# Fillers before attention, routing reordered, an early gather of zeros, and more fillers behind the transposed row numbers

**Profiler page.** How to read it: one execution, slowest core, us unless ns; L and a number is a source line. 1 busy time by engine, 2 the same in 40 slices (tenths; PEclk the granted TensorE clock), 3 DMA queues, 4 the chain that set the end, 5 groups by cost and what they waited for, 6 DMA issues and landing times.

```text
span 800.6 us, 14741 instructions
## 1 busy us (share of the span) xinstructions
PE 781.9 (98%) x5244; PEld 709.3 (89%) x5245; DVE 527.2 (66%) x922; ACT 379.3 (47%) x720; POOL 143.4 (18%) x209
## 2 busy tenths in 40 slices
PE   5999999899999999999999999999999999999998
PEld 4899987699999999998888888888888888888898
DVE  6788887757454543647878888666766765676542
ACT  4777774546444454535444445332443443344232
POOL 5544441413324123100000001000200100010021
PEclk9999999799999999999999999999999999999999
DMA  9777761664533442531111111101210210120011
GB/s 217 183 206 199 199 210 53 158 200 168 187 119 117 157 143 93 198 116 31 53 39 41 41 40 61 57 21 40 79 33 27 66 55 20 40 80 20 0 40 40
DMA packets 60094, 77.02 MB, mean 96 GB/s; under 512 B 12785, under 2 KB 49678, under 8 KB 58894
## 3 DMA queue, kind: packets, MB, share of 16 engines
q1 hardware_dynamic: 55694, 65.37, 27.3%
q0 software_dynamic: 4352, 11.04, 4.4%
HBM read 66.92 MB, written 9.48 MB: 95 GB/s over the span
## 4 chain that ended last, share of the span: by engine, by line
PE 95%; ACT 2%; issue 1%; DVE 1%; DMA 1%; POOL 0%; ACTq 0%; DVEq 0%
PE sums L1184 9%; PE high_banks L1184 9%; PE sums L1125 9%; PE low_banks L1114 7%; PE scores L1114 7%; PE scores L1178 6%; PE scores L1177 6%; PE scores L1174 6%; PE low_banks L1174 5%; PE low_banks L1178 5%; PE low_banks L1177 5%; PE high_banks L1125 4%; PE scores L952 4%; PE sums L968 3%; PE high_banks L941 3%; PE sums L959 2%
## 5 line engine op out<-in xcount | busy, mean ns | idle before, releaser
L658 POOL DMA_INDIRECT out<-out_sb,placed x24 | 25.0, 1042 | 444.2 <-ACT out_sb L872 438.3
L861 ACT ACTIVATE part<-scores 128x512 f32<-128x512 f32 x72 | 43.0, 598 | 129.1 <-DVE part L1661 86.0
L1548 DVE TENSOR_TENSOR wab_lo<-wab_raw,wab_hi 128x640 fp32r<-128x640 f32 x72 | 59.0, 820 | 11.9 <-ACT wab_hi L793 11.9
L867 ACT ACTIVATE h_hi<-held 128x512 fp32r<-128x512 f32 x72 | 43.3, 626 | 48.1 <-DVE held L1657 36.3
L1670 DVE TENSOR_TENSOR h_lo<-held,h_hi 128x512 fp32r<-128x512 f32 x72 | 49.1, 685 | 18.6 <-ACT h_hi L867 18.6
L1532 DVE SCALAR_TENSOR_TENSOR h_lo<-low_banks,h_hi 128x432 fp32r<-128x432 f32 x32 | 19.3, 605 | 54.8 <-ACT h_hi L780 54.6
L793 ACT ACTIVATE wab_hi<-wab_raw 128x640 fp32r<-128x640 f32 x72 | 52.6, 732 | 1.9 <-DVE wab_raw L1543 1.9
L1174 PE MATMUL low_banks<-direct_hi,wab_hi 128*128 128x512 f32 x132 | 51.4, 390 | 0.4 <-DVE mixed_lo L1573 0.4
L1178 PE MATMUL low_banks<-direct_hi,wab_lo 128*128 128x512 f32 x132 | 51.7, 391 | 0.0
L1177 PE MATMUL low_banks<-yT_lo,wab_hi 128*128 128x512 f32 x132 | 51.6, 391 | 0.0
L861 ACT ACTIVATE part<-low_banks 128x512 f32<-128x512 f32 x36 | 21.5, 597 | 60.0 <-DVE part L1661 38.3
(11 more groups left out here) (264 smaller groups left out, 2187.7 us busy)
## 6 DMA issues: line engine op xcount, KB each, us to landing
wab_raw<-in_wab SPq DMA_DIRECT2D x36, 384.0 KB, 3.6
w_raw<-in_w SPq DMA_DIRECT2D x8, 1536.0 KB, 6.5
w_raw<-in_w SPq DMA_DIRECT2D x32, 384.0 KB, 4.5
tok<-in_tok SPq DMA_DIRECT2D x48, 192.0 KB, 3.2
qk_all<-in_chan SPq DMA_DIRECT2D x48, 192.0 KB, 3.3
xd<-xst SPq DMA_DIRECT2D x24, 192.0 KB, 1.9
wout_raw<-in_wout SPq DMA_DIRECT2D x1, 1536.0 KB, 6.5
wout_raw<-in_wout SPq DMA_DIRECT2D x1, 768.0 KB, 4.4
```

Of the source, the lines that this page charges most:

```text
L861: act.activation(to[:, :], of[:, :], ACT.Copy).then_inc(kept, 1)
L867: act.activation(h2_hi[h2_at(s)][:, :], held[home[order[s]]][:, :], ACT.Copy).then_inc(h2h, 1)
L1548: dve.tensor_tensor(wab_lo[n % 2][:, blocks, :], wab_raw[n % 2][:, 6 * part:6 * part + 5, :], wab_hi[n % 2][:, blocks, :].bitcast(fp32), A ...
```

**Timings so far.**

| what | value |
|---|---|
| median of three runs | 802.78 us (802.0 to 802.84) |
| profiled execution, its own time | 801.86 us |
| span of the profile | 800.6 us |
| TensorE busy | 781.9 us, 98% of the span |
| VectorE, ScalarE, GpSimd busy | 66%, 47%, 18% |
| TensorE busy in 0 to 5, 5 to 10, 10 to 15, 15 to 20 us | 0.35, 2.07, 4.05, 5.00 us |
| TensorE busy in 140 to 145, 145 to 150, 150 to 155 us | 3.92, 2.53, 4.76 us |
| granted clock in the same three stretches | 0.61, 0.50, 0.87 |
| DMA share in 5 to 10, 10 to 15, 15 to 20, 20 to 25 us | 1.08, 1.07, 1.08, 0.78 |
| first TensorE product that waits for input data | 4.65 us |
| square root of the norms on ScalarE: table load, then the operation | from 138.83 us, 1.28 us and 0.22 us |
| VectorE's `hit` and `in_block` operations ahead of `in_low` | 0.76 us and 0.76 us |

**Task.**

```python
# causal gated linear attention, B=4 H=8 S=768 D=48
for t in range(S):
    state = f[:, :, t, :, None] * state + k_t (outer) v_t      # f = sigmoid(f_logit)
    y[:, :, t] = q_t @ state
x = y.transpose(0, 2, 1, 3).reshape(3072, 384)
# mixture of experts, top 1 of E=8, hidden 1024
logits = normalized(x) @ normalized(expert_emb).T / tau
expert_idx = argmax(logits); gate_w = softmax(logits)[expert_idx]
for e in range(8):
    out[expert_idx == e] = gate_w * (relu(x @ w1[e]) @ w2[e])
# second feed forward, hidden 1536
return ((out @ w_a) * (out @ w_b)) @ w_out
```

**Patch.** GpSimd sets `ones` first, and TensorE runs seven fillers on it before any input has come, and eight more behind the exponents of each of the first two tiles. In the routing, `hit` goes, the row number is multiplied in by VectorE's `in_low` operation (and, for ScalarE's eight tiles, in `in_block`, behind the fourth `in_low`), VectorE makes 16 tiles of `in_low` and ScalarE eight, and ScalarE makes them ahead of the square root and its table load. GpSimd gathers row 0 of x (zeros) once, before it waits for the list. Behind the transposed row numbers stand eight fillers, not three. The third tile is transposed ahead of the wait for the groups' sizes, `group` waits for one low part and all high parts, and the first block of `up` takes the products with low parts of x last.

```diff
--- before.py
+++ after.py
@@ -53,7 +53,7 @@
     RING = LATE
     MIDDLE = TOKENS // 2
     EARLY = TILES - B + 1
-    BY_DVE = 17
+    BY_DVE = 16
     assert 2 + C <= FULL
     assert C == 6 and KM == 3 and wab_in.shape[1] == C * F2
 
@@ -86,6 +86,7 @@
     column = sb("column", [P, P], f16)
     block_start = sb("block_start", [P, TILES])
     row_no = sb("row_no", [P, TILES], f16)
+    row_f = sb("row_f", [P, TILES])
     token = sb("token", [P, TILES], i32)
     place_row = sb("place_row", [P, TILES], i32)
     pairs = sb("pairs", [P, TILES, 2])
@@ -177,7 +178,6 @@
     cursor[0] = yT_at
     in_low = sb("in_low", [P, TILES, P], f16)
     in_block = sb("in_block", [P, TILES, TILES], f16)
-    hit = sb("hit", [P, TILES, TILES], f16)
     for name, shape in dict(norm=[P, TILES], inv=[P, TILES], m=[P, TILES], d=[P, TILES, E],
                             first=[P, TILES, E], r=[P, TILES], oh=[P, E, TILES],
                             z=[P, TILES, E], v=[P, E, TILES], v2=[P, E, TILES],
@@ -308,7 +308,7 @@
     xz2 = bank[6][:, 0:HP * (2 * D + E)].rearrange("p (a n) -> p a n", a=HP)
     last_xz = xz, xz2, xz, bank[2][:, 0:HP * (2 * D + E)].rearrange("p (a n) -> p a n", a=HP)
     STATES = B + TILES - (B - 1)
-    FOR_PE, FOR_DVE, SETUP = 5, 7, 16
+    FOR_WARMTH, FOR_PE, FOR_DVE, SETUP = 1, 6, 8, 16
 
 
     (AFTER_P1, AFTER_P6, AFTER_R11, AFTER_P7, AFTER_R21, AFTER_R12), PRODUCTS = range(1, 7), 6
@@ -479,9 +479,8 @@
         sp_eng.wait_ge(groups_ready, 1)
         sp_eng.wait_ge(table_stored, 16)
         sp_eng.wait_ge(zero_written, 32)
+        sp_eng.wait_ge(xin_loaded[TB - 1], 32)
         for j in range(1, NT):
-            if j == 2:
-                sp_eng.wait_ge(xin_loaded[TB - 1], 16)
             begin = sp_eng.value_load(tile_begin[0:1, j:j + 1], min_val=0, max_val=TOKENS)
             sp_eng.dma_start(source[:, (j - 1) * TB:j * TB], token_table[bass.ds(begin, T), :].rearrange("(t p) o -> p (t o)", p=P),
                              allow_slow_non_contiguous=True).then_inc(next_loaded if j == 1 else later_loaded, 16)
@@ -533,18 +532,18 @@
     @block.gpsimd
     def _(pool):
 
+        pool.memset(ones[:, :], 1.0).then_inc(const_ready, 1)
         for i in range(2):
             pool.memset(sp[i][:, :, :, D:], 0.0).then_inc(const_ready, 1)
         pool.memset(ident[:, :], 0.0).then_inc(const_ready, 1)
         pool.memset(tri[:, :], 1.0).then_inc(const_ready, 1)
-        pool.wait_ge(const_ready, 4)
+        pool.wait_ge(const_ready, 5)
         pool.affine_select(out=ident[:, :], in_=ident[:, :], compare_op=ALU.not_equal, fill=1.0, base=0,
                            pattern=[[-1, P]], channel_multiplier=1).then_inc(const_ready, 1)
         pool.memset(carry[:, :, 1:], 1.0)
         pool.memset(carry[:, :, 0:1], 0.0).then_inc(const_ready, 1)
         pool.affine_select(out=tri[:, :], in_=tri[:, :], compare_op=ALU.is_ge, fill=0.0, base=0,
                            pattern=[[1, P]], channel_multiplier=-1).then_inc(const_ready, 1)
-        pool.memset(ones[:, :], 1.0).then_inc(const_ready, 1)
         for b in range(B):
             pool.memset(state[b][:, :, :], 0.0).then_inc(state_ready, 1)
         pool.memset(r["emb3"][0:E, :, :, :], 0.0)
@@ -561,6 +560,7 @@
 
         def later_constants():
             pool.memset(none[:, :], 0)
+            pool.memset(place_row[:, :], 0)
             pool.memset(every[:, :], 1.0)
             pool.memset(after_strict[:, :], 1.0)
             pool.memset(tri_strict[:, :], 1.0).then_inc(const_ready, 1)
@@ -577,6 +577,8 @@
             pool.iota(tile_start[:, :], pattern=[[TW, NT]], base=0, channel_multiplier=0, allow_small_or_imprecise_dtypes=True)
             pool.iota(column[:, :], pattern=[[1, P]], base=0, channel_multiplier=0,
                       allow_small_or_imprecise_dtypes=True).then_inc(const_ready, 1)
+            pool.iota(row_f[:, :].rearrange("p (c b) -> p c b", c=C), pattern=[[P, C], [C * P, B]], base=1 - MIDDLE, channel_multiplier=1,
+                      allow_small_or_imprecise_dtypes=True)
             pool.iota(block_start[:, :], pattern=[[P, TILES]], base=1, channel_multiplier=0,
                       allow_small_or_imprecise_dtypes=True).then_inc(const_ready, 1)
             pool.iota(row_no[:, :].rearrange("p (c b) -> p c b", c=C), pattern=[[P, C], [C * P, B]], base=1 - MIDDLE, channel_multiplier=1,
@@ -618,6 +620,9 @@
         pool.wait_ge(zero_written, 32)
         for b in range(B):
             pool.wait_ge(x_stored[b], 16 * C + 16)
+        pool.wait_ge(const_ready, SETUP)
+        pool.indirect_dma_start(out=xin[:, TB - 1, :], out_offset=None, in_=xd,
+                                in_offset=bass.IndirectOffsetOnAxis(ap=place_row[:, 0:1], axis=0)).then_inc(xin_loaded[TB - 1], 16)
         pool.wait_ge(token_ready, 1)
 
         def gather_x(j):
@@ -625,8 +630,8 @@
                 index = source[:, (j - 1) * TB + t:(j - 1) * TB + t + 1] if j else token[:, t:t + 1]
                 if j:
                     pool.wait_ge(x1T_done, j * TB - TB + t + 1)
-                    if t == TB - 1:
-                        pool.wait_ge(xin_loaded[t], j * 16)
+                if t == TB - 1:
+                    pool.wait_ge(xin_loaded[t], j * 16 + 16)
                 pool.indirect_dma_start(out=xin[:, t, :], out_offset=None, in_=xd,
                                         in_offset=bass.IndirectOffsetOnAxis(ap=index, axis=0)).then_inc(xin_loaded[t], 16)
 
@@ -757,14 +762,15 @@
                 act.wait_ge(ssq1_ready, m + 2)
 
 
-        act.wait_ge(ssq_ready, TILES)
-        act.activation(r["norm"][:, :], ssq_all[:, :], ACT.Sqrt).then_inc(norm_ready, 1)
         act.wait_ge(low_known, 1)
         for i in range(BY_DVE, TILES):
             act.activation(off[:, i - BY_DVE, :], column[:, :], ACT.Square, bias=r["low"][:, i:i + 1], scale=-1.0).then_inc(rest_ready, 1)
         act.wait_ge(rest_ready, TILES - BY_DVE)
         act.activation(in_low[:, BY_DVE:, :], off[:, :, :], ACT.Relu, bias=1.0, scale=-1.0).then_inc(rest_ready, 1)
-        for i in range(PAIRS):
+        w1_high(0, 0)
+        act.wait_ge(ssq_ready, TILES)
+        act.activation(r["norm"][:, :], ssq_all[:, :], ACT.Sqrt).then_inc(norm_ready, 1)
+        for i in range(1, PAIRS):
             w1_high(0, i)
 
         def x1_high(j, t):
@@ -917,6 +923,12 @@
 
     @block.tensor
     def _(pe):
+        def keep_warm(n, to=5):
+            for _ in range(n):
+                pe.matmul(bank[to][:, 0:P], ones[:, :], ones[:, :], start=True, stop=True)
+
+        pe.wait_ge(const_ready, FOR_WARMTH)
+        keep_warm(7, 7)
         pe.wait_ge(const_ready, FOR_PE)
 
         def exponents(m, b, early=False):
@@ -985,6 +997,8 @@
                 m = c * B + b
                 if not (first and b < 1):
                     exponents(m - 1, (b - 1) % B, early=first and b < 2)
+                    if first and b < 3:
+                        keep_warm(8 if b < 2 else 8, 7)
                 if not (first and b < 2):
                     keys(m - 2, (b - 2) % B, early=first and b < 3)
                 if not first:
@@ -1034,10 +1048,6 @@
             rows_and_logits(TILES - 2, 2, last_xz[2])
             rows_and_logits(TILES - 1, 3, last_xz[3])
 
-        def keep_warm(n):
-            for _ in range(n):
-                pe.matmul(bank[5][:, 0:P], ident[:, :], ones[:, :], start=True, stop=True)
-
         chunk(0, first=True)
         with pe.Fori(1, C) as c:
             chunk(c)
@@ -1086,10 +1096,10 @@
         pe.wait_ge(token_ready, 2)
         pe.wait_ge(x_ready, TILES + 1)
         pe.transpose(bank[6][0:TILES, 0:P], r["token"][:, :], ident[:, :]).then_inc(tokenT_done, 1)
-        keep_warm(3)
+        keep_warm(8)
 
         def transpose_tile(j, t):
-            pe.wait_ge(xin_loaded[t], j * 16 + 16)
+            pe.wait_ge(xin_loaded[t], j * 16 + (32 if t == TB - 1 else 16))
             for k in range(KM):
                 last_op = pe.transpose(bank[t][:, P * k:P * k + P], xin[:, t, P * k:P * k + P], ident[:, :])
             last_op.then_inc(x1T_done, 1)
@@ -1109,6 +1119,15 @@
                 if f >= 4:
                     pe.wait_ge(h1l, j * FB1 + f - 3)
                 cols = slice(P * f, P * f + P)
+                if f == 0:
+                    for w in (w1_hi, w1_lo):
+                        for k in range(KM):
+                            pe.matmul(bank[0][:, 0:n], w[:, k, cols], x1_hi[:, k, 0:n], start=(k == 0 and w is w1_hi), stop=False)
+                    pe.wait_ge(x1l, j * TB + -(-n // P))
+                    for k in range(KM):
+                        last_op = pe.matmul(bank[0][:, 0:n], w1_hi[:, k, cols], x1_lo[:, k, 0:n], start=False, stop=(k == KM - 1))
+                    last_op.then_inc(up_done, 1)
+                    continue
                 for k in range(KM):
                     for w, x in ((w1_hi, x1_hi), (w1_hi, x1_lo), (w1_lo, x1_hi)):
                         last_op = pe.matmul(bank[f % 4][:, 0:n], w[:, k, cols], x[:, k, 0:n],
```

(15 more changed lines are left out.)

**Outcome.** The kernel now needs 0.57% more time.

The changed kernel takes 806.61 us (median of 5 runs, 805.56 to 808.1) against 802.23 us for the kernel before beside it: a ratio of 1.0057, 95% interval 1.0045 to 1.0068. It is slower by 4.4 us, where 797.4 us was forecast. The profiled execution took 808.1 us, with a span of 806.8 us, 6.2 us longer than before's.

A forecast was written before the change was run, and what follows sets the result against it. The prediction took TensorE, busy 98% of the span, to bound the kernel nearly everywhere. It summed 802.8 - 2.5 (start) - 2.9 (routing) = 797.4 us, with a range of 794.8 to 800.2.

The forecast's parts named there:

- Time won there should reach the end.: Whole kernel: TensorE, busy 98%, bounds it nearly everywhere; time won in the two places where it waits shortens the total.
- strongest way to a slower kernel: Early fillers don't raise the speed, sixteen hold first keys up by 5 us; 804.9 us; slower by over 0.2%: chance 0.04.
- The two gains that it summed: 2.5 us won at the kernel's start and 2.9 us won in the routing.
- The start: First attention tiles: early fillers raise TensorE's speed, winning some 4 us, counted as 2.5 us after losses.
- loads that become the wait: At the start, VectorE and the loads, saturated until 20 us, become the wait for part of the rest.
- The routing: Between attention and expert products: an earlier list, earlier gather, up on high parts and more fillers win 2.9 us.
- The term of the list: Routing: with ScalarE's in_low moved and a VectorE operation of 0.76 us gone, the list is ready about 1.4 us earlier.
- The term of the earlier use of the gather: Routing: the gather begins 0.9 us after the list; using that instruction earlier should cut about 0.5 us.
- The term of waiting for high parts only: Start of up, at 153.16 behind the last low part: waiting for high parts only gives 0.8 us more.
- The eight fillers: Routing: five more fillers at 0.5 us each fill a wait for the gather, perhaps bringing the clock back from 0.50 earlier.

**Why the prediction was wrong.**

**The main cause.** The forecast was 797.4 us, and the kernel took 806.6 us, 4.4 us more than before. The cause is none of the terms that were summed: the change lengthened TensorE's program by some 116 instructions ahead of the expert loop, and with the loop at its new place TensorE is idle for 4.2 us on its way from the first expert group to the second, with nothing else to wait for. Its granted clock then falls to 0.50 for 6.8 us, which costs about another 3.1 us. Shown from both sides: the old kernel with 116 instructions more, in a branch that is never taken, took 808.65 us instead of 802.1 and had a gap of 3.4 us at that point; the changed kernel with 140 such instructions more had no gap and took 800.83 us; with 256 more the gap was back, at 4.9 us, and the time 806.69 us. By the medians the place of the loop costs 806.61 - 800.83 = 5.8 us, and the change without that effect wins 1.2 us. That the idle time is the fetch of instructions is read from the traces: in all four with a gap a packet of 16384 bytes comes on an instruction queue as the first group ends, and a second one 3 us later, near whose end TensorE goes on; in the four without such a gap no second packet follows.

The size of a block is in the traces as well: one packet of 16384 bytes for 255.8 instructions of TensorE in the second feed forward, and the gap of 4.2 us came back, at 4.9 us, with 256 instructions more. The loop, some 690 instructions, is gone through six more times from 190 to 365 us without such a packet, so the gap is a matter of the first time through. The loop has one path for narrow groups of tokens and one for wide ones, and the first three groups are narrow. That it is the jump over the unused wide path or the one back to the loop's start that finds its target missing fits the two packets 3 us apart, but which of the two it is, and at which instruction the border lies, stays open: with 20 instructions fewer than in the changed kernel the gap was still 3.9 us (807.68 us in all).

**"Time won there should reach the end."** This is the step that failed, and it gave the result its sign. Up to the last product of the first group the lead of 0.9 us did hold; behind it 4.2 us of idle time and the low clock stood in its place. The prediction took the added fillers for time on TensorE only, and not for code. Its strongest way to a slower kernel, early fillers that don't raise the speed, was another mechanism: they did raise it (1.16 us for the first scores batch, not 2.08). The two gains that it summed were also too large: 5.4 us expected, 1.2 us measured (800.83 us) where the loop's place did no harm.

**The start: 2.5 us expected, 1.3 us measured.** The mechanism was right: the first scores batch took 1.16 us, not 2.08, and attention was 0.97 us ahead in the changed kernel. With the early fillers alone taken out, and the loop kept by unused instructions at the place without a gap, the kernel took 802.14 us against 800.83. The size was off by something that the prediction named and sized too small: loads that become the wait. With the batches shorter, TensorE came sooner to the transposes of the experts' embeddings, which wait for a load of 0.5 KB (5.53 us to land) behind the saturated ones (DMA share 1.03 from 5 to 15 us), and stood idle from 15.28 to 16.75 us. The granted clock then was 0.50 until about 22 us, and the y products took 1.95 us as before.

**The routing: 2.9 us expected, about 0 measured.** Without the early fillers the changed kernel took 802.14 us, ratio 0.9999 to before. The term of the list, 1.4 us, was 0.35 us in the changed trace: the list is ready at 142.58 instead of 143.90, and 0.97 us of that is attention's. ScalarE's `in_low` was out of the way, but VectorE's became the wait: with two per-row operands they come every 0.23 us (12 in 2.76 us), where it was 0.17 (17 in 2.85), and with the multiplication of 0.35 us for ScalarE's tiles VectorE's part took 4.77 us instead of 4.32, though an operation of 0.76 us had gone.

The term of the earlier use of the gather, 0.5 us, came as far as the issue: the first real gather began 0.35 us behind the start of the operation that writes the row numbers for it, not 1.05. But the first tile's transposes then came 4.88 us behind the list, where it was 4.47. The early gather, 128 reads of the same row, took 5.4 us to land, and in the pair of kernels with and without it the DMA engines moved 106 to 140 GB/s with it, beside the weights' load, and 369 to 396 GB/s in the same stretch without it. Without it the first tile came 1.2 us earlier, but the expert products began at the same time (152.15 against 152.19), so it isn't what bounds their start. The kernel took the same too (ratio 0.9983 against 0.9985), though in its trace the second group began 1.31 us late by weights that landed late, so its time alone doesn't price that gather.

The term of waiting for high parts only, 0.8 us, gave nothing: from the first tile's transposes to the first expert product it is 4.82 us after and 4.79 before. That product comes 1.4 us behind the small product that stands for the fourth tile after the change, and 1.25 us behind it before; what holds it there stays open. The eight fillers took 0.45 us each, but the clock was at 0.50 until about 151.9 us (a mean of 0.81 from 150 to 155), as before until 151.3 (0.87). In the trace of the kernel with 140 unused instructions it was back at about 145, and the expert products didn't begin earlier for it.

**What to carry to other kernels.**

Where a branch or a loop over a long body follows, added instructions are also a shift of all code behind them: look for an idle time with no releaser right at a jump, and for instruction packets beside it, before any cause is sought in the data. Here a gain of 1.2 us and a loss of 5.8 us came from the same edit, so a change should be timed at two places of the code, with unused instructions in a branch that isn't taken, before it is kept or thrown away. The gap on the busy TensorE cost more than itself: about 3.1 us by the low clock behind 4.2 us idle.

**What the runs showed of the hardware.**

- Instructions that are never executed changed the time by 0.8%: 802.1 to 808.65 us for 116 of them, and 806.6 to 800.83 us for 140.
- An expert loop of some 690 instructions (counted from the program, four a filler and two for other products) was gone through six more times without a fetch of TensorE's instructions, from 190 to 365 us. Three of these passes took a path that the passes up to then had jumped over.
- At the start the trace of before has a granted clock of 1.00 in the table, while the scores took 2.08 us, twice their later time; the kernel after has it too, with the short time of 1.16 us. For the first 20 us of before the lengths of the batches tell the speed, and the clock column doesn't.
- A gather of 128 times the same row of 1536 bytes took 5.4 us to land in the changed kernel and 6.5 us in the one with 140 unused instructions, where the gathers of different rows behind the first of them landed in 3.0 to 3.4 us. Beside it the DMA engines moved 106 to 140 GB/s, against 369 to 396 without it.
- VectorE's compare of 128x128 values with one per-row operand came every 0.17 us; compare and multiply with two such operands, every 0.23 us.
